# Queries' decays as one reciprocal of the backward scan, in place of a small reciprocal and a forward scan

### Which function is being tuned?

```
B, H, S, D = 4, 8, 768, 48          # w: decays, uniform in 0.8 to 0.95
for t in range(S):
    cur = einsum('bhd,bhe->bhde', u * k[t], v[t])
    y[t] = einsum('bhd,bhde->bhe', r[t], state + cur)
    state = w[t][..., None] * state + einsum('bhd,bhe->bhde', k[t], v[t])
x = y as (3072 tokens, 384)
x = moe(x)      # (384 -> 2048), gate h * relu6(h + 3) / 6, (2048 -> 384)
return moe2(x)  # the same shapes, gate h * sigmoid(h)
```

### Which lines change?

`back` at token t is the product of all decays from t to the end of the unit, so the queries' decays, `fwd`, are its reciprocals, element by element. The kernel after computes them so, with one reciprocal of 112 x 4 x 128 elements. The reciprocal of four elements and the forward scan are gone, and the semaphore between them. The tile `fwd_add` keeps its zeros for the matmuls that only warm TensorE up, and is named `zeros`.

```diff
             def scan(a, w, loaded, count):
...
                     scan_back(w, 0, HALF).then_inc(back_done, 1)
                     dve.wait_ge(half_scanned, 1)
+
+            def forward(a):
                 dve.wait_ge(back_done, a + 1)
                 if some(a):
                     dve.wait_ge(rt_done, a)
-                nc.vector.reciprocal(segs(fwd_add[:, :])[:, :, 0:1], p_last).then_inc(start_done, 1)
-
-            def forward(a, w):
-                dve.wait_ge(start_done, a + 1)
-                nc.vector.tensor_tensor_scan(fwd[:, :], w[:, 0:PAIRS * SEG], fwd_add[:, :], 0.0, ALU.mult, ALU.add).then_inc(fwd_done, 1)
+                nc.vector.reciprocal(segs(fwd[:, :])[:, :, 0:C], segs(back)[:, :, 0:C]).then_inc(fwd_done, 1)
...
             def first_products(b):
                 rk, w, v = firsts[b]
-                forward(b, w)
+                forward(b)
...
                     if k == FORWARD:
-                        forward(a, w)
+                        forward(a)
```

More of the change, by code:

```diff
@@ L92, in build @@
         passing = [nc.dram_tensor(f"passing{m}", (P, PAIRS * P), f32, kind="Internal").ap() for m in range(2)]
-        fwd_add = sb("fwd_add", [KROWS, PAIRS * SEG], until=early)
+        zeros = sb("zeros", [KROWS, PAIRS * SEG], until=early)
         back_add = sb("back_add", [KROWS, PAIRS * SEG], until=early)
@@ L264, in build @@
         back_done = sem("back_done")
-        start_done = sem("start_done")
         fwd_done = sem("fwd_done")
@@ L559, in _ @@
         def _(pool):
-            nc.gpsimd.memset(fwd_add[:, :], 0.0).then_inc(filled, 1)
+            nc.gpsimd.memset(zeros[:, :], 0.0).then_inc(filled, 1)
             nc.gpsimd.memset(u_rows, 0.0).then_inc(u_zeroed, 1)
@@ L1414, in spin_matmuls @@
                 for _ in range(count):
-                    nc.tensor.matmul(into[:, 0:2 * C], fwd_add[:, 1:1 + C], fwd_add[:, 1:1 + C].unsqueeze(1).to_broadcast([KROWS, 2, C]),
+                    nc.tensor.matmul(into[:, 0:2 * C], zeros[:, 1:1 + C], zeros[:, 1:1 + C].unsqueeze(1).to_broadcast([KROWS, 2, C]),
                                      start=True, stop=True)
```

### What does the profiler show before the change?

How to read it: one execution, slowest core, us unless ns; L and a number is a source line. 1 busy time by engine, 2 the same in 40 slices (tenths; PEclk the granted TensorE clock), 3 DMA queues, 4 the chain that set the end, 5 groups by cost and what they waited for, 6 DMA issues and landing times.

```text
span 869.9 us, 14884 instructions
## 1 busy us (share of the span) xinstructions
PE 860.5 (99%) x5731; PEld 705.7 (81%) x5731; DVE 576.5 (66%) x930; ACT 339.2 (39%) x572; POOL 227.2 (26%) x252
## 2 busy tenths in 40 slices
PE   9999999999999999999999999999999999999996
PEld 7888888888888888888888888888788888788885
DVE  8898677766776776554356676656774557655545
ACT  6743233333333333333345454436333335333331
POOL 2243335323352323232661410306030006000000
PEclk9999999999999999999999999999999999999999
DMA  9556345534352543310322110100500000200002
GB/s 275 179 153 168 96 128 121 123 84 121 77 126 70 138 101 85 96 50 1 146 73 73 72 40 34 73 0 1 143 4 0 1 1 1 73 1 1 1 0 73
DMA packets 76332, 65.31 MB, mean 75 GB/s; under 512 B 49040, under 2 KB 65264, under 8 KB 76272
## 3 DMA queue, kind: packets, MB, share of 16 engines
q1 hardware_dynamic: 74352, 59.38, 25.2%
q10 hardware_dynamic: 1920, 5.11, 1.6%
HBM read 50.85 MB, written 13.63 MB: 74 GB/s over the span
## 4 chain that ended last, share of the span: by engine, by line
PE 96%; DVE 2%; ACT 1%; issue 0%; POOL 0%; DVEq 0%; ACTq 0%; POOLq 0%
PE bank L1300 8%; PE bank L1319 8%; PE bank L1320 8%; PE bank L1323 8%; PE bank L1301 7%; PE bank L1302 7%; PE bank L1563 7%; PE bank L1564 7%; PE bank L1565 7%; PE bank L1542 6%; PE bank L1544 6%; PE bank L1543 6%; PE bank L1357 2%; PE bank L1376 2%; PE bank L1387 2%; PE bank L1365 1%
## 5 line engine op out<-in xcount | busy, mean ns | idle before, releaser
L736 ACT CAST g_hi<-g 128x512 fp32r<-128x512 f32 x189 | 117.4, 621 | 247.3 <-PE bank L1323 108.1
L1003 DVE TENSOR_TENSOR g_lo<-g,g_hi 128x512 fp32r<-128x512 f32 x189 | 150.0, 795 | 91.6 <-ACT g_hi L736 91.2
L998 DVE SCALAR_TENSOR_TENSOR g<-g,bank 128x512 f32<-128x512 f32 x96 | 65.9, 686 | 118.7 <-ACT g L728 117.7
L728 ACT ACTIVATE g<-bank,half 128x512 f32<-128x512 f32 x96 | 66.1, 689 | 136.7 <-PE bank L1302 136.3
L1319 PE MATMUL bank<-g_hi,w_hi 128*128 128x512 f32 x288 | 112.7, 391 | 0.0
L1323 PE MATMUL bank<-g_hi,w_lo 128*128 128x512 f32 x288 | 112.1, 389 | 0.0
L1320 PE MATMUL bank<-g_lo,w_hi 128*128 128x512 f32 x288 | 112.1, 389 | 0.0
L1300 PE MATMUL bank<-x_hi,w_hi 128*128 128x512 f32 (+1 forms) x282 | 111.8, 396 | 0.0
L1301 PE MATMUL bank<-x_lo,w_hi 128*128 128x512 f32 (+1 forms) x282 | 110.0, 390 | 0.0
L1302 PE MATMUL bank<-x_hi,w_lo 128*128 128x512 f32 (+1 forms) x282 | 109.8, 389 | 0.0
L1563 PE MATMUL bank<-g_hi,w_hi 128*128 128x512 f32 x279 | 108.9, 390 | 0.4 <-DVE x L1217 0.4
(11 more groups left out here) (195 smaller groups left out, 1482.3 us busy)
## 6 DMA issues: line engine op xcount, KB each, us to landing
x<-w SPq DMA_DIRECT2D x15, 768.0 KB, 4.3
unit_in<-rk_fm SPq DMA_DIRECT2D x21, 448.0 KB, 4.9
unit_in<-rkv_tm SPq DMA_DIRECT2D x20, 288.0 KB, 4.7
unit_in<-rkv_tm SPq DMA_DIRECT2D x40, 144.0 KB, 4.6
unit_in<-w_fm SPq DMA_DIRECT2D x22, 226.2 KB, 4.6
x_saved<-x ACTq DMA_DIRECT2D x6, 768.0 KB, 5.3
x<-x_saved SPq DMA_DIRECT2D x6, 768.0 KB, 5.9
out<-x SPq DMA_DIRECT2D x22, 192.0 KB, 3.1
```

Source lines behind the costliest of these rows:

```text
L736: nc.scalar.copy(g_hi[:, p, :], g[:, p, :]).then_inc(ghi_done, 1)
L1003: nc.vector.tensor_tensor(g_lo[:, p, :], g[:, p, :], g_hi[:, p, :].bitcast(f32), ALU.subtract).then_inc(glo_done, 1)
```

### How long did it take before?

| | |
|---|---|
| time of the profiled execution | 871.65 us |
| its span | 869.9 us |
| PE (TensorE) busy | 860.5 us, 99% |
| DVE (VectorE) busy | 576.5 us, 66% |
| ACT (ScalarE) busy | 339.2 us, 39% |
| POOL (GpSimd) busy | 227.2 us, 26% |
| mean granted clock of TensorE | 0.999 |
| L998 DVE, gating, 128x512, x96 | 65.9 us, mean 686 ns |

### Faster or slower?

Run time went up by 3.7%.

The kernel after takes 902.56 us (median of four runs, 900.67 to 908.90) against 871.12 us before: ratio 1.0371, 95% interval 1.0344 to 1.0398. It is slower by 31 us.

A forecast was written before the change was run, and what follows sets the result against it. The prediction took TensorE, busy for 99% of the span, to set the time, with VectorE mattering where TensorE waits for it. Terms of 12, 11 and 12 us, together about 35 us, gave 906 us, range 886 to 924.

The forecast's parts named there:

- That the reciprocal is slow for each element: VectorE's new reciprocal: about 9 ns per element, so 512 cost about 4.9 us against 1.37 before, 3.5 us more per unit.
- The start: First stage: its four units lie one behind another on the path, 4 x 3.5 = 14 us, of which 12 count.
- The first step of the loop: The 70 us behind the first stage: five units add 17.5 us to VectorE's 63.65, 11 us more than room.
- The other units: The 15 units after: mostly hidden, but the reduction already waits for GpSimd's work behind the scan; 0.8 us each, 12 us.
- The rival, 868.5 us: Reciprocal's 37 ns over a copy is fixed latency; 512 elements pass one a cycle, saving 0.68 us per unit; faster: chance 0.09.

### Why was the prediction right, and where its terms were not?

The kernel after takes 902.56 us and not 871.12; the prediction was 906 us. The main cause: the reciprocal of 512 elements per partition takes VectorE 3.31 us, and the forward scan with the small reciprocal took 1.37 us. The queries' decays end about 2 us later in each unit, and that reached the end in three ways, none of which is a matter of VectorE's share of the span: 6.4 us in the first stage, 5.0 us in the first step of the loop, 17.7 us in the three steps behind it. The last three units cost nothing.

- **That the reciprocal is slow for each element.** Right, and the decisive step. It was read from 181 ns for four elements against 144 ns for a copy of one. The size was off: 4.9 us were estimated, 3.31 measured. The difference of two short instructions overstates the slope. With 288 elements at 1954 ns, the slope is (1954 - 181)/284 = 6.2 ns per element, and (3307 - 1954)/224 = 6.0 further on, against (692 - 144)/511 = 1.07 ns for a copy. The Trainium skill, "VectorE: DVE Perf Modes", section "First, the fixed hardware budget", gives the iterative divide a repeat count of 8; as an estimate that would be 8 times a copy's slope, and the measured one is 5.8 times it.
- **The start: 12 us predicted, 6.4 measured.** The mechanism held: the four units are a chain on VectorE. With the large reciprocal there alone the kernel took 878.93 us, 8.1 us over before, and keeping TensorE's clock up in that stage changed nothing clear of the noise (878.41 us). The term was mis-sized with the price of the reciprocal: 4 x 1.94 = 7.8 us, of which 1.1 us went into VectorE's idle time before the first gating of a tile (4.4 us before, 3.3 after).
- **The first step of the loop: 11 us predicted, 5.0 measured.** The prediction added 17.5 us for five units to VectorE's work and took what had no room. The trace has the decays of four units there, not five, and the price was too high. With both put right its own count gives 4 x 1.94 + 63.65 - 70 = 1.4 us, less than was measured: so busy time against room did not give this term. What TensorE lost shows as single waits, 3.0 us in this step of the kernel after (1.6 for GpSimd's decayed queries, 1.0 for ScalarE, 0.4 for VectorE's low parts), and as a granted clock of 0.98. That most of it comes from VectorE's time is shown by 1.95 us of unused reciprocal in each later unit of the kernel before, placed so that the decays were not late: this step lost 4.4 us, the others nothing, and the kernel took 875.75 us. Late queries alone cost this step something too: 2.7 us with two unused multiplications on GpSimd.
- **The other units: 12 us predicted, 17.7 measured.** The prediction named the right path, the reduction that already waited for GpSimd's work behind the scan, but gave it 0.8 us a unit for a delay of 3.5; it took 1.1 (17.7/16) for a delay of 2.1. Where two units follow each other as closely as in the second step, one unit's serial path (backward scan, forward decays, GpSimd's products, reduction, mask) was about 14.5 us, an estimate, under the 15.4 us that TensorE needs in that time; after, the path is 16.58 us. So the units there come about 1 us later each, and the last unit of a step is late: at the end of each of three steps TensorE stands idle for 2.1 us for it. With only the queries delayed, by three unused multiplications on GpSimd in the kernel before, the same steps lost 17.7 us, with a path of 16.61. With GpSimd's own products moved ahead of its wait for the reciprocal, they lost 2.5 us and the kernel took 887.18 us instead of 902.56.
- **The rival, 868.5 us**, took the 37 ns for a fixed latency. The 3.31 us rule it out.

So the direction, the chain at the start and the path of the later units were right, the count of room in the first step was not, and three terms of 12, 11 and 12 us stood for 6.4, 5.0 and 17.7. That the sum of 35 us came near the measured 29 to 31 is in part luck: the price was 1.8 times too high, and the later units' share of the delay too low. With the measured price and the right counts of units, the prediction's own method would have given 6.7 + 1.4 + 7.1 = about 15 us, 886 us, the lower end of its range.

### What carries over to other kernels?

Before a scan or a product is replaced by a reciprocal, price the reciprocal by its elements: here it cost 6.0 to 6.2 ns for each one per partition, where a scan took 2.3 (1191/516). Where work alternates between two engines, add up one unit's whole round and hold it against the pace of the engine that sets the time: slack of 1 us there decides, not the 66% that VectorE was busy. And when an engine stands idle for a late input, look for independent work of its own that is queued behind the wait; one exchange of two calls was worth 15 us in the kernel after, and nothing (870.94 us) in the kernel before, where that path wasn't the longest.

### What was not expected of the hardware?

A wait of TensorE at a step's end can cost more than its length. In the kernel after it waits 2.13 us before 202.74 us, and a moment later the granted clock falls. Stretches of the kernel after (busy time of PE, PEld, DVE, ACT and POOL, then the granted clock, the DMA share and GB/s):

```profile
200.00:205.00 5.00, 2.87 (x11) 2.06 (x10) 4.54 (x12) 0.00 (x0) 1.78 (x4) 0.92 0.81 190
205.00:210.00 5.00, 5.00 (x18) 3.92 (x18) 1.19 (x2) 2.00 (x3) 0.00 (x0) 0.74 0.00 1
210.00:215.00 5.00, 5.00 (x24) 4.14 (x23) 2.78 (x6) 2.31 (x5) 0.00 (x0) 1.00 0.00 0
```

Means of 0.92 and 0.74 are 3.4 us at 1.2 GHz in place of 2.4, 5 x 0.08 + 5 x 0.26 = 1.7 us of TensorE's work, and from 202.74 us on TensorE is busy throughout. In its timeline a matmul follows the last after 0.43 us there and after 0.23 us elsewhere:

```profile
202.74 0.50 PE L1297 MATMUL bank<-x_hi,w_hi 128*128 128x512 f32 x1 [2.13 <-DVE x_lo L1041]
203.07 0.39 PE L1298 MATMUL bank<-x_lo,w_hi 128*128 128x512 f32 x1
...
205.11 0.63 PE L1299 MATMUL bank<-x_hi,w_lo 128*128 128x512 f32 x1
205.54 0.63 PE L1297 MATMUL bank<-x_hi,w_hi 128*128 128x512 f32 x1
```

It doesn't follow every such wait. In the same execution TensorE waits 2.08 us before 286.77 us and 2.06 us before 369.25 us, and the clock stays whole:

```profile
285.00:290.00 5.00, 3.23 (x14) 2.71 (x15) 3.61 (x11) 0.69 (x1) 0.78 (x2) 1.00 0.60 131
290.00:295.00 5.00, 5.00 (x23) 4.14 (x23) 2.52 (x4) 2.88 (x5) 0.00 (x0) 1.00 0.00 0
```

With the large reciprocal in the later units alone the clock also fell behind the wait at the end of step 4 (0.66 in 365 to 370 us), and that step took 84.1 us where it took 82.5 us in the kernel after, with the same wait and the clock at 1.00. So a fall cost about 1.6 us there. What decides whether the clock falls isn't known.

The fall is a part of why step 2 lost 9.4 us and steps 3 and 4 about 4. Another is that step 2 has a unit more, and TensorE's waits in it are 5.1 us, against 2.3 and 2.5 us. With two unused multiplications on GpSimd, where the clock of step 2 was 1.00, the steps lost 4.2, 1.8 and 1.8 us, in the same proportion. The four runs after also differ more (900.67 to 908.90 us, mean clocks 0.991 to 0.980) than those before (870.99 to 871.38): a kernel whose TensorE has gaps became less even from run to run. That this spread comes from the clock is what the records suggest; no run isolated it.
